# An fp32 attention and two-MLP kernel: an order of transfers and copies at the start, and the order of the second MLP's last step

## The diff under test

Three places are touched. At the start, SyncE's queue issues the fifth unit's window of v ahead of the fourth block of first-MLP weights, and the sixth unit's q ahead of the fifth block. In the interleaved attention, ScalarE takes a turned k out of PSUM as the first thing of its tick, and no longer as nearly the last, behind the two pooled exponentials of another unit; the first four units keep their order. In the second MLP the fourth right operand (index 3) is split in the step after the chunk's last (`over`), no longer in that last step (`renew`). The last step of all computes its products in another order, 0, 1, 2, 4, 5, 3, 6, so that X is summed before Y, with another placing of the down products between them, and VectorE forms the first elementwise product, then c22, then the first low part, and c12 after it.

```diff
+SECONDS = (), (0,), (1,), (2, 3), (4, 5), (), ()
+LAST_ORDER = 0, 1, 2, 4, 5, 3, 6
+LAST_SECONDS = (), (0,), (1, 2), (5,), (3, 4), (), ()
...
             load_q(4)
+            load_vwin(4)
             load_block1(3)
-            load_vwin(4)
+            load_q(5)
             load_block1(4)
-            load_q(5)
...
-                for i in range(N7):
+                for i in range(N7) if n < STEPS - 1 else LAST_ORDER:
                     product(n, i)
                     if n > 0:
-                        for tt in ((), (0,), (1,), (2, 3), (4, 5), (), ())[i]:
+                        for tt in (SECONDS if n < STEPS - 1 else LAST_SECONDS)[i]:
                             down_2(n - 1, tt)
...
             def attention(g):
+                for u in at_tick(g, 1, -5, TURN_SKEW):
+                    if leads(u) and not alone(u):
+                        take_k(u)
                 for u in at_tick(g, 6, 2):
                     exp_local(u)
...
                 for u in at_tick(g, 1, -5, TURN_SKEW):
-                    if leads(u):
+                    if alone(u):
                         take_k(u)
...
                 if over:
+                    split_right_hi(c, 3)
                     split_right_hi(c, 4)
...
-                if renew:
-                    split_right_hi(c + 1, 3)
...
-                act.wait_ge(up_done, N7 * n + 5)
+                act.wait_ge(up_done, N7 * n + (5 if n < STEPS - 1 else 4))
...
+            def last_products():
+                n = STEPS - 1
+                dve.wait_ge(up_done, N7 * n + 5)
+                dve.wait_ge(c11_ready, n + 1)
+                nc.vector.tensor_tensor(prod[0], X_BANK, c11_sb, ALU.mult).then_inc(pr1_ready, 1)
+                dve.wait_ge(u3_taken, n + 1)
+                dve.wait_ge(up_done, N7 * n + 6)
+                nc.vector.tensor_tensor(c22_sb, Y_BANK, u3_sb, ALU.add).then_inc(c22_ready, 1)
+                split_product_lo(n, 0)
+                dve.wait_ge(up_done, N7 * n + 7)
+                dve.wait_ge(u2_taken, n + 1)
+                nc.vector.tensor_tensor(c12_sb, Y_BANK, u2_sb, ALU.add).then_inc(c12_ready, 1)
+                dve.wait_ge(c12_ready, n + 1)
+                dve.wait_ge(c22_ready, n + 1)
+                nc.vector.tensor_tensor(prod[1], c12_sb, c22_sb, ALU.mult).then_inc(pr2_ready, 1)
+                split_product_lo(n, 1)
...
                 if over:
+                    split_right_lo(c, 3)
                     split_right_lo(c, 4)
...
+                if n == STEPS - 1:
+                    last_products()
+                    break
...
-                if renew:
-                    split_right_lo(c + 1, 3)
...
-                if n == STEPS - 1:
-                    split_product_lo(n, 0)
...
-                if n < STEPS - 1:
-                    split_product_lo(n, 0)
+                split_product_lo(n, 0)
```

## The program it belongs to

```python
out_up = np.repeat(sm_attn(q_d, k_d, v_d), 4, axis=2)
mask = np.abs(pos[:, None] - pos[None, :]) < 4
out_local = softmax(where(mask, scale * q @ k.T, -1e9)) @ v
x = (out_up + out_local).transpose(0, 2, 1, 3).reshape(2304, 512)
h = x @ w_in                               # 512 x 2048
g = s * maximum(h, 0) ** 2 + b
x = g @ w_out                              # 2048 x 512
out = ((x @ w_a) * (x @ w_b)) @ w_out2     # 512 x 1536, 1536 x 512
```

## Baseline

| | |
|---|---|
| median of 3 runs | 980.62 us (979.5 to 980.95) |
| the profiled execution's own time | 983.54 us |
| its span | 981.8 us, 18320 instructions |
| TensorE, matmuls busy | 956.3 us (97%) |
| VectorE busy | 618.1 us (63%) |
| ScalarE busy | 472.6 us (48%) |
| GpSimd busy | 200.4 us (20%) |
| mean granted TensorE clock | 0.982 |
| chain that ended last | PE 87%, ACT 6%, DVE 4%, issue 2%, DMA 1% |

### One profiled run, no edit

One profiled execution on the slowest core, in us unless ns is written; L12 is line 12 of the kernel. 1 busy time (PEld: TensorE's weight loads), 2 busy tenths in 40 slices (PEclk: granted clock), 3 DMA queues, 4 the chain that ended last, 5 costly groups with the idle time before them and its releaser, 6 DMA issues.

```text
span 981.8 us, 18320 instructions
## 1 busy us (share of the span) xinstructions
PE 956.3 (97%) x6902; PEld 901.6 (92%) x6902; DVE 618.1 (63%) x1087; ACT 472.6 (48%) x1112; POOL 200.4 (20%) x216
## 2 busy tenths in 40 slices
PE   6799999999999999999999999999999999999998
PEld 5699999999999999999999999999899999999996
DVE  5778756565655566656546666666866657766642
ACT  4757544444545454545444543444643435544432
POOL 2200211001210011200011133333333333333310
PEclk7689999999999999999999999999999999999999
DMA  8336220111310122101041052222442222422201
GB/s 198 104 115 164 68 68 20 44 44 44 84 29 20 44 60 76 43 20 44 14 136 50 25 161 66 65 65 65 129 131 74 86 65 65 130 66 65 71 27 65
DMA packets 129352, 71.41 MB, mean 73 GB/s; under 512 B 63248, under 2 KB 120304, under 8 KB 129264
## 3 DMA queue, kind: packets, MB, share of 16 engines
q1 hardware_dynamic: 128224, 69.94, 25.2%
q10 hardware_dynamic: 1040, 0.29, 0.1%
HBM read 60.76 MB, written 9.44 MB: 72 GB/s over the span
## 4 chain that ended last, share of the span: by engine, by line
PE 87%; ACT 6%; DVE 4%; issue 2%; DMA 1%; SPq 0%; ACTq 0%; DVEq 0%
PE bank L712 27%; PE bank L648 18%; PE bank L662 18%; PE bank L728 15%; ACT sml L771 2%; PE bank L616 2%; PE bank L599 1%; PE bank L609 1%; PE bank L561 1%; PE bank L567 1%; ACT smp L762 1%; PE bank L541 1%; ACT kT L750 1%; DVE wx L1045 1%; PE bank L585 1%
## 5 line engine op out<-in xcount | busy, mean ns | idle before, releaser
L712 PE MATMUL bank<-wx 128*128 128x384 f32 x1512 | 287.6, 336 | 0.6 <-ACT u L947 0.6
L712 PEld LDWEIGHTS bank<-wx 128*128 128x128 f32 x1512 | 267.0, 188 | 14.9 <-ACT u L947 0.9
L662 PE MATMUL bank<-g_hi,wx 128*128 128x288 f32 x1024 | 232.0, 302 | 0.0
L648 PE MATMUL bank<-wx 128*128 128x288 f32 x1536 | 229.8, 298 | 0.0
L648 PEld LDWEIGHTS bank<-wx 128*128 128x128 f32 x1536 | 211.0, 189 | 3.4 <-issue 0.2
L1196 POOL TENSOR_TENSOR raw<-raw 128x256 f32<-128x256 f32 x144 | 142.8, 1011 | 304.0 <-DVE wx L1116 263.7
L662 PEld LDWEIGHTS bank<-g_hi,wx 128*128 128x128 f32 x1024 | 171.4, 188 | 3.5 <-issue 0.2
L728 PE MATMUL bank<-wx 128*128 128x512 f32 x648 | 173.4, 394 | 0.8 <-DVE wx L1116 0.8
L662 PE MATMUL bank<-g_lo,wx 128*128 128x288 f32 x512 | 151.6, 296 | 0.0
L728 PEld LDWEIGHTS bank<-wx 128*128 128x128 f32 x648 | 119.3, 188 | 17.2 <-DVE wx L1116 1.5
L859 ACT ACTIVATE relu<-bank 128x288 f32<-128x288 f32 x128 | 52.4, 409 | 155.7 <-PE bank L648 155.5
(11 more groups left out here) (70 smaller groups left out, 889.4 us busy)
## 6 DMA issues: line engine op xcount, KB each, us to landing
raw<-in_moe_w_b SPq DMA_DIRECT2D x72, 128.0 KB, 2.3
raw<-in_moe_w_a SPq DMA_DIRECT2D x72, 128.0 KB, 2.3
raw<-in_moe_w_out SPq DMA_DIRECT2D x36, 256.0 KB, 2.8
vnat<-in_v SPq DMA_DIRECT2D x32, 144.0 KB
o_transposed<-o_sb SPq DMA_DIRECT2D x8, 576.0 KB, 3.2
o_raw<-o_transposed SPq DMA_DIRECT2D x6, 768.0 KB, 5.6
out<-y SPq DMA_DIRECT2D x18, 256.0 KB, 2.3
natq<-in_q SPq DMA_DIRECT2D x63, 72.0 KB, 2.1
```

Source lines behind the costliest of these rows:

```text
L648: mm = nc.tensor.matmul(HB[:, 0:HALF], wi(w, kd, f), xs(x, c % 2)[:, kd], start=(kd == 0 and j == 0), stop=(kd == KD - 1 and j == 2))
L662: mm = nc.tensor.matmul(ACC[o][:, 0:HALF], wo(w, f, o), g[:, slot % GB, :], start=(f == 0 and j == 0), stop=(f == F1 - 1 and j == 2))
L712: mm = nc.tensor.matmul(dst, left(w, n, a, kd), right(x, i)[:, kd * HC:(kd + 1) * HC], start=(opens and kd == 0 and m == 0), stop=(kd == K ...
```

## Expected

TensorE, busy 97% of the span, was taken to bound the kernel, so only its few waits could be won. The terms 2.4 + 0.4 + 0.6 - 0.5 = 2.9 us led from 980.62 to 977.7 us, range 976.0 to 979.6.

## Timing with the edit

Change in run time: -0.28%.

The changed kernel takes 977.78 us (median of 10 runs, 976.99 to 978.42) against 980.42 us before (10 runs, 979.5 to 980.95). The ratio is 0.9972, with a 95% interval of 0.9963 to 0.9981: faster by 2.6 us, 0.28%.

The account below looks back on a forecast made before the run.

Parts of the forecast that it names:

- the largest term: Interleaved attention: copying the turned k ahead of two pooled exponentials removes TensorE's 12 waits, 2.4 us gained.
- to take the wait's price from the idle time: Interleaved attention: TensorE's 2.5 us in 12 waits for the k copy was counted as 2.4 us gained.
- The other half of that step: Interleaved attention: the pooled exponentials' result is wanted only ticks later, and the relu behind them starts when it did.
- The wait for the sixth unit's q: Start: the 2.9 us transfer wait goes, but the next up product needs a relu, so only 0.4 us is gained.
- a net loss of 0.5 us: Chunk ends: two removed waits gain 0.4 us in all, delayed output stores lose 0.9 in all; net loss 0.5.
- The 0.2 us that the move returned: Chunks' ends: the move removes two waits on the first elementwise product, 0.4 us in all.
- One route of the loss: Step after each chunk's end: extra split delays weight piece, weight loads, output stores, then ScalarE's split; 0.45 us lost each.
- to price the extra split by that one route: Step after each chunk's end: one more split, about 0.8 us, counted only through delayed output stores, 0.45 us each.
- 0.6 was forecast: Last step: first down product's 0.76 us wait goes, second half's operands come about 0.55 us earlier; 0.6 us gained.
- The rival of the forecast: k waits return at the next instruction, delayed stores cost 0.8 us twice: about 980.8 us, not faster; no separate chance.

## Afterwards

### Why the time was right though its terms were not

The changed kernel took 977.78 us, where 977.7 was forecast. That it came so near is luck, since errors cancelled. For the k copy, the transfers at the start, the fourth right operand and the last step, in this order, the matmuls of the traces give 4.1 + 0 - 1.6 + 0.3 = 2.8 us, where the forecast had 2.4 + 0.4 - 0.5 + 0.6 = 2.9 us; 2.64 us were measured.

**The main cause of the gain is that ScalarE's copy of the turned k no longer stands behind two pooled exponentials.** With that edit alone the kernel took 976.63 us, 4.6 us less than the kernel before beside it (981.25 us), ratio 0.9947 (0.9934 to 0.9959), and its matmuls gained 4.1 us over the first MLP. The forecast named this as the largest term and gave 2.4 us: its mechanism was right, its size was not. The failed step is to take the wait's price from the idle time that the profile gives for TensorE's matmuls, 2.5 us in twelve waits, 0.18 us each as a rule. The time from the up matmuls to the q turn behind them became 0.34 us shorter, since a matmul of 0.295 us overlaps the next by about 0.16 us when nothing holds it up, and the profile counts idle time only from its end. The weight load's idle time ahead of the same turn, 0.38 us, was nearer. The other half of that step held in eleven of the twelve places: the exponentials run about 0.53 us later and no matmul waits for it; at the first place the 0.72 us won were lost again to a wait for another sum.

**The wait for the sixth unit's q was rightly discounted.** The forecast said that it goes as a wait for a transfer but not as time, since the next product needs a relu that ScalarE reaches at 46.97 us. After the change the q turn started at 45.44 us instead of 47.53, and the product stood 1.48 us for that relu. The forecast's 0.4 us were not found, though not excluded either: with the transfers alone reordered the kernel took 980.64 us against 981.25, a ratio of 0.9994 (0.9985 to 1.0003). The two traces by themselves mislead here: they show 2.9 us won by 60 us, because the one profiled execution of before had its granted clock at 0.50 behind this idle stretch. A kernel with the start of before, and a q wait of 2.06 us in it, was 3.0 us ahead at that place too.

**Moving the fourth right operand cost 1.6 us, where a net loss of 0.5 us was forecast.** With it put back into the chunk's last step and all else changed, the kernel took 976.12 us against 977.78, and its matmuls lost 0.03 us over the two chunk ends, where those of the changed kernel lost 1.63 us. The 0.2 us that the move returned at each chunk's last step were as forecast. One route of the loss is there too: the later weight piece delays the weight loads on SyncE's queue, then the output stores behind them, then ScalarE's next copy and the first down matmuls, 0.26 us each time (0.45 was counted). How much of this is the change is not shown, as the same matmuls moved by up to 0.6 us in the traces of kernels that leave this step alone. The failed step is to price the extra split by that one route. VectorE and ScalarE work through most of that step without a pause, so the split, 0.84 us on ScalarE and 0.94 us on VectorE, pushes what follows, and two things that follow on VectorE were just in time. The fourth right operand's own low part comes 0.27 us late for its product (0.51 us lost in matmul starts). And c22, the sum of Y and u3 that must be taken before the seventh product may use its bank, starts at 698.58 us, right behind two weight splits, though ScalarE had u3 copied by 697.69; the weight load of the seventh product waits 0.28 us for it (0.24 us lost). These two cost 0.75 us at each chunk's end.

**The last step's order brought 0.3 us, where 0.6 was forecast.** That the first down matmuls no longer wait 0.76 us is right: they start at once behind the last product. What was missed is that the fourth product, which c22 needs, now comes right before the last product, and that one may only start when c22 has been taken: its weight load stands 0.46 us for c22, where c22 used to be ready 1.2 us ahead of it. The last product starts 0.16 us later, so c12 and the second low part come only 0.3 us earlier than before, and not 0.55. The second half of the down matmuls waits 0.30 us, and the end of the kernel hangs on that half.

The rival of the forecast, by which the k waits would return at the next instruction and the stores cost 0.8 us twice, was wrong in its first part and too mild in its second: one k wait of twelve returned, and the chunk ends cost 1.6 us net, where it had 1.2, and more than half of it by other routes.

### What to carry to other kernels

Price a wait of a pipelined TensorE by the distance between starts, or by the idle time of the weight load ahead of it, and not by the idle time of the matmul row: here 0.18 us of idle time in that row were 0.34 us. When work is moved into another step, write down each later consumer on that engine's list with its slack, and not only the one chain that already waits; here the step into which the split went had no free place in it, since both helpers work through it nearly without a pause. Before a difference of two traces is put down to the change, compare each profiled execution with its kernel's median, and look for the same lead in a kernel that leaves that place alone.

### What the runs showed of the hardware

The granted clock after an idle stretch differed between executions with nearly the same work: at 0.50 (1.2 GHz) for some 7 us behind 2.9 idle us in one trace, and whole behind 2.1 idle us in another. It cost the first about 2.6 us: a kernel with the same start and the whole clock led by 0.13 us at the q turn and by 2.72 us at 60 us. What decides it no run here shows.
